# Unrounded fp32 outputs for eight query groups, and another order of the beginning, in a fused attention and two-MLP kernel

**Trace summary.** One profiled execution on the slowest core, in us unless ns is written; L12 is line 12 of the kernel. 1 busy time (PEld: TensorE's weight loads), 2 busy tenths in 40 slices (PEclk: granted clock), 3 DMA queues, 4 the chain that ended last, 5 costly groups with the idle time before them and its releaser, 6 DMA issues.

```text
span 990.8 us, 17131 instructions
## 1 busy us (share of the span) xinstructions
PE 978.1 (99%) x6378; PEld 910.1 (92%) x6378; DVE 494.7 (50%) x1260; ACT 418.3 (42%) x1017; POOL 236.3 (24%) x312
## 2 busy tenths in 40 slices
PE   7999999999999999999999999999999999999998
PEld 3666899999999999999999999999999999999997
DVE  6788877777777777535567532112112112112211
ACT  4677766566666666434335433113112113112111
POOL 7568665344344434163000000000000000000000
PEclk9999999999999999999999999999999999999999
DMA  8533412222222220031022201001001001001001
GB/s 321 174 141 107 159 50 78 77 77 76 78 71 77 77 78 13 2 97 32 2 71 101 85 1 33 1 1 33 0 0 32 0 0 32 0 0 32 0 0 32
DMA packets 26379, 55.47 MB, mean 56 GB/s; under 512 B 2637, under 2 KB 11981, under 8 KB 26313
## 3 DMA queue, kind: packets, MB, share of 16 engines
q1 hardware_dynamic: 26056, 53.91, 16.7%
q10 hardware_dynamic: 256, 0.70, 0.2%
HBM read 45.30 MB, written 4.87 MB: 51 GB/s over the span
## 4 chain that ended last, share of the span: by engine, by line
PE 94%; DVE 2%; POOL 1%; DMA 1%; issue 1%; ACT 1%; SPq 0%; POOLq 0%; DVEq 0%; ACTq 0%
PE ps L648 30%; PE ps L581 20%; PE ps L658 15%; PE ps L596 10%; PE ps L511 4%; PE ps L560 4%; PE ps L497 4%; PE ps L536 3%; PE ps L527 2%; PE ps L489 2%; PE ps L541 1%; DVE xs L960 1%; DMA wout<-w_out 0%; PE ps L614 0%; POOL wtile L410 0%
## 5 line engine op out<-in xcount | busy, mean ns | idle before, releaser
L648 PE MATMUL ps<-xc,wtile 128*128 128x384 f32 x1728 | 311.1, 336 | 0.0
L648 PEld LDWEIGHTS ps<-xc,wtile 128*128 128x128 f32 x1728 | 301.6, 188 | 5.1
L581 PE MATMUL ps<-xs,wtile 128*128 128x256 f32 x1728 | 226.7, 283 | 0.1
L581 PEld LDWEIGHTS ps<-xs,wtile 128*128 128x128 f32 x1728 | 213.5, 189 | 1.6 <-DVE xs L960 0.3
L1080 DVE TENSOR_TENSOR prod_c<-ps,prod_c 128x384 f32<-128x384 f32 x72 | 40.2, 558 | 293.2 <-PE ps L648 293.2
L658 PE MATMUL ps<-wod,uc 128*128 128x512 f32 x648 | 160.6, 393 | 0.0
L658 PEld LDWEIGHTS ps<-wod,uc 128*128 128x128 f32 x648 | 120.5, 188 | 23.6 <-DVE uc L1083 1.3
L405 POOL TENSOR_SCALAR probs<-probs,row_inv 128x128 f32<-128x128 f32 (+2 forms) x144 | 81.4, 577 | 189.8 <-DVE row_inv L917 189.5
L596 PE MATMUL ps<-us,w 128*128 128x256 f32 x864 | 115.8, 283 | 0.9 <-DVE us L1014 0.9
L699 ACT ACTIVATE probs<-probs,row_min 128x128 f32<-128x128 f32 (+2 forms) x144 | 83.9, 583 | 67.8 <-DVE row_min L907 66.7
L851 ACT ACTIVATE prod_c<-ps 128x384 f32<-128x384 f32 x72 | 35.4, 492 | 180.4 <-PE ps L648 180.4
(11 more groups left out here) (82 smaller groups left out, 1033.0 us busy)
## 6 DMA issues: line engine op xcount, KB each, us to landing
qk_raw<-qk SPq DMA_DIRECT2D x31, 608.0 KB, 3.9
w_raw<-w_gv SPq DMA_DIRECT2D x12, 512.0 KB, 3.2
v_raw<-v_l SPq DMA_DIRECT2D x16, 320.0 KB, 4.3
out<-act_T SPq DMA_DIRECT2D x18, 256.0 KB, 2.7
kb<-ka SPq DMA_DIRECT2D x30, 144.0 KB, 2.3
w_raw<-w SPq DMA_DIRECT2D x8, 512.0 KB, 5.4
w3T<-w3t SPq DMA_DIRECT2D x7, 512.0 KB, 6.0
wo_raw<-wo SPq DMA_DIRECT2D x12, 256.0 KB, 2.7
```

The source lines that it names most:

```text
L581: mm = pe.matmul(ps[:, up_bank(n), j * CB:(j + 1) * CB], up_w(t, a, j, kt), xs[:, c % 2, b, kt, :], start=(kt == 0 and x == 0), stop=(kt = ...
L648: mm = pe.matmul(ps[:, slot + j, 0:CC], up_w(t, a, j, kt), xc[:, b, kt, :], start=(kt == 0 and x == 0), stop=(kt == KT - 1 and x == 2))
```

**Old kernel.**

| | before |
|---|---|
| median of 3 runs | 993.08 us (992.85 to 993.34) |
| profiled execution, its own time | 992.57 us |
| its span in the trace | 990.8 us |
| TensorE busy | 978.1 us (99%) |
| VectorE, ScalarE, GpSimd busy | 494.7, 418.3, 236.3 us |
| granted TensorE clock in the 40 slices | 9 (nine tenths or more) in each |
| chain that ended last, by engine | PE 94%, DVE 2%, POOL 1%, DMA 1%, issue 1%, ACT 1% |

**Computes.**

```python
scores = q @ k.T / 8 + (cum[:, None] - cum[None, :])     # cum = cumsum(log(clip(f, 1e-4, 1)))
scores = where(causal, -1e9, scores); scores -= max(scores)
attn = exp(scores); attn = attn / (sum(attn) + 1e-9)
x = attn @ v                                             # heads side by side: 2304 x 512
x = ((x @ w1) * (x @ w2) @ w3) @ w_out                   # 512 -> 1024 -> 1024 -> 512
xn = x / sqrt(mean(x * x) + 1e-6) * rms_g
out = (silu(xn @ w_gate) * (xn @ w_val)) @ moe2_w_out    # 512 -> 1536 -> 512
```

**Modification.** In the first four pairs, the slots of query tiles 0 and 1 (8 of 80 slots) are "plain": the transposed weights are copied once, as fp32, and multiplied as fp32 with a copy of v that is not split (two matmuls, of 256 and 128 columns, instead of three of 256); the low part and the two additions of VectorE drop out there, and ScalarE's copy of the output is its final value. GpSimd makes the copy of v for these pairs. The copy has zero columns so that the output of each head lands on its own 64 partitions. The waits count only what is still made.

At the beginning, seven dummy fp32 matmuls of 128 columns run first; w_out is loaded in eight parts, head 0's q and k move from ScalarE's DMA queue to behind w_out's sixth part, and head 1's behind v and w3's second tile. Four pieces instead of three stand before slot 0, two each in slots 0 and 1, and 24 are spread over slots 2 to 22. The second copy of k for heads 0 and 1 moves from GpSimd to ScalarE, and head 1's first copy of k behind the first normalisation. The addition of 1e-9 to the row sums moves from VectorE to ScalarE, in every slot.

```diff
+    def plain(s):
+        return s < 5 * BATCH_PAIRS and s % 5 in (0, 3)
     def w34_pieces(s):
-        if s < 0:
-            return range(3)
-        return range(3 + s * 29 // B_SLOT, 3 + (s + 1) * 29 // B_SLOT) if s < B_SLOT else range(0)
+        def done(s):
+            return (0, 4, 6, 8)[s + 2] if s < 2 else 8 + (s - 1) * 24 // (B_SLOT - 2)
+        return range(done(s - 1), done(s)) if s < B_SLOT else range(0)
...
+            def load_wout(fb):
+                sp.dma_start(wout[:, fb, :], w_out[fb * P:(fb + 1) * P, :]).then_inc(wout_in[fb], 16)
             sp.dma_start(first[:, 0:2 * P], w3t[0, :, 0:2 * P]).then_inc(w3_first, 16)
-            sp.dma_start(wout[:, 0, :], w_out[0:P, :]).then_inc(wout_first, 16)
-            sp.dma_start(wout[:, 1, :], w_out[P:2 * P, :]).then_inc(wout_in[0], 16)
-            sp.dma_start(first[:, 2 * P:FT * P], w3t[0, :, 2 * P:FT * P]).then_inc(w3_in[0], 16)
+            load_wout(0)
             load_wout(1)
+            sp.dma_start(first[:, 2 * P:4 * P], w3t[0, :, 2 * P:4 * P]).then_inc(w3_second, 16)
             load_wout(2)
+            load_wout(3)
+            sp.dma_start(first[:, 4 * P:FT * P], w3t[0, :, 4 * P:FT * P]).then_inc(w3_in[0], 16)
+            load_wout(4)
+            load_wout(5)
+            load_qk(0)
+            load_wout(6)
+            load_wout(7)
+            load_w3(1)
+            load_v(0)
             load_qk(1)
-            load_v(0)
+            load_w3(2)
...
             def pair_v(p):
+                if p < BATCH_PAIRS:
+                    dst = v_plain[:, p % 2, :, :].rearrange("p k (x n) -> p k x n", x=3)[:, :, 0::2, :]
+                    pool.tensor_copy(dst, v_raw[:, :, :, :]).then_inc(v_copied, 1)
...
             def probs_v(s):
+                if plain(s):
+                    side = grp // 3
+                    for kt in range(2):
+                        mm = pe.matmul(ps[:, o_bank(s), kt * P:256], v_plain[:, p % 2, kt, 64 * side:64 * side + P],
+                                       pT_plain[:, s % 2, HI, kt * 256 + kt * P:kt * 256 + 256],
+                                       start=(kt == 0), stop=(kt == 1), skip_group_check=True)
+                    mm.then_inc(o_ps, 1)
+                    return
...
+            pe.wait_ge(ones_set, 1)
+            for _ in range(7):
+                pe.matmul(ps[:, SC, 0:P], ones[:, :], ones[:, :], start=True, stop=True)
             for w in w34_pieces(-1):
                 w34_piece(w)
...
+            def k_copy(h):
+                act.wait_ge(qk_in[h], 16)
+                act.activation(kb[0:64, h, :], qk_raw[0:64, h, QW:QW + S], ACT.Copy).then_inc(k_twice, 1)
+            def add_eps(s):
+                act.activation(row_inv[:, c0:c0 + n], row_sum[:, c0:c0 + n], ACT.Identity,
+                               bias=eps_col[:, 1:2]).then_inc(summed_eps, 1)
...
-            act.dma_start(qk_raw[:, 0, :], qk[0]).then_inc(qk_in[0], 16)
...
             def invert_sums(s):
-                dve.wait_ge(expd, units_to(s))
-                dve.tensor_scalar(inv, total, 1e-9, None, ALU.add).then_inc(summed_eps, 1)
                 dve.wait_ge(summed_eps, s + 1)
                 dve.reciprocal(inv, inv).then_inc(inv_ready, 1)
             def pT_lo_part(s):
+                if plain(s):
+                    return
...
             def add_o(s):
+                if plain(s):
+                    return
```

More of the change, by code:

```diff
@@ L46, in evacs_to, with plain_to, sums_to, lows_to @@
         return EVACS_PAIR * (s // 5) + FIRST_EVAC[s % 5] + (2 if s % 5 == 2 else 1)
+    def plain(s):
+        return s < 5 * BATCH_PAIRS and s % 5 in (0, 3)
+    def plain_to(s):
+        return sum(plain(x) for x in range(s + 1))
+    def sums_to(s):
+        return evacs_to(s) - plain_to(s)
+    def lows_to(s):
+        return units_to(s) - 2 * plain_to(s)
     def free_after(h):
@@ L128, in fused_kernel @@
         g_col, _ = at("g_col", [P, KT], F32)
-        eps_col, _ = at("eps_col", [P, 1], F32)
+        eps_col, _ = at("eps_col", [P, 2], F32)
         row_min, _ = at("row_min", [P, 4], F32)
@@ L133, in fused_kernel @@
         LATE = place[0]
-        xs, _ = at("xs", [P, 2, 2, KT, CB], F32R)
+        xs, XS_PLACE = at("xs", [P, 2, 2, KT, CB], F32R)
         us, _ = at("us", [P, 2, 2, CB], F32R)
@@ L146, in fused_kernel @@
         probs, _ = at("probs", [P, 2, 896], F32)
-        pT, _ = at("pT", [P, 2, 2, 1024], F32R)
+        pT, PT_AT = at("pT", [P, 2, 2, 1024], F32R)
+        pT_plain, _ = at("pT_plain", [P, 2, 2, 1024], F32, PT_AT)
+        v_plain, _ = at("v_plain", [P, 2, 5, 3 * D], F32, XS_PLACE)
         assert place[0] <= nc.sbuf_usable_end, place[0]
@@ L179, in fused_kernel @@
         padded, clipped = sem("padded"), sem("clipped")
-        warm = sem("warm")
+        warm, ones_set, eps_set = sem("warm"), sem("ones_set"), sem("eps_set")
         f_in, logged, summed, parted, cum_saved = (sem(n) for n in ("f_in", "logged", "summed", "parted", "cum_saved"))
@@ L190, in fused_kernel @@
         v_hi, v_ready = sem("v_hi"), sem("v_ready")
+        v_zero, v_copied = sem("v_zero"), sem("v_copied")
         score_ps, biased, expd = sem("score_ps"), sem("biased"), sem("expd")
@@ L195, in fused_kernel @@
         o_ps, o_copied, x_part, x_ready = sem("o_ps"), sem("o_copied"), sem("x_part"), sem("x_ready")
-        wout_first = sem("wout_first")
-        wout_in = [sem(f"wout_in{i}") for i in range(4)]
-        w3_first = sem("w3_first")
+        wout_in = [sem(f"wout_in{i}") for i in range(FT)]
+        w3_first, w3_second = sem("w3_first"), sem("w3_second")
         w3_in = [sem(f"w3_in{i}") for i in range(FT)]
@@ L238, in o_bank @@
             return U if s % 2 == 1 and s < B_SLOT - 3 else O
-        def o_free(s):
-            return evacs_to(s - 2 if s < B_SLOT - 2 else s - 1)
         def v_parts(x):
@@ L246, in v_parts, with pT_place @@
             return hi[:, :, 0::3, :], hi[:, :, 1:3, :]
-        def pT_place(s, i, part):
+        def pT_place(s, i, part, pT=pT):
             t, _, _, _ = unit_place(s, i)
@@ L265, in load_qk @@
                     sp.wait_ge(k_ready, h - 1)
+                if 2 <= h < 4:
+                    sp.wait_ge(k_twice, h - 1)
                 sp.dma_start(qk_raw[:, h % 2, :], qk[h]).then_inc(qk_in[h % 2], 16)
@@ L284, in load_w3 @@
                 sp.dma_start(w3T[n][:, :, :].rearrange("p f n -> p (f n)"), w3t[n]).then_inc(w3_in[n], 16)
-            def load_wout(i):
-                sp.dma_start(wout[:, 2 * i:2 * i + 2, :],
-                             w_out[2 * i * P:(2 * i + 2) * P, :].rearrange("(i p) n -> p i n", p=P)).then_inc(wout_in[i], 16)
+            def load_wout(fb):
+                sp.dma_start(wout[:, fb, :], w_out[fb * P:(fb + 1) * P, :]).then_inc(wout_in[fb], 16)
             def load_w12(t):
@@ L308, in _ @@
                              cum_parts[1:2, part, :].bitcast(F32)).then_inc(cum_in[1], 16)
-            load_wout(3)
-            load_w3(1)
             sp.dma_start(cum_dram.rearrange("h a s -> h (a s)"),
@@ L320, in _ @@
                     load_v(p + 1)
-                if s < FT - 2:
-                    load_w3(s + 2)
+                if s < FT - 3:
+                    load_w3(s + 3)
                 if s == 2:
@@ L373, in head_k @@
                 pool.wait_ge(k_hi, h + 1)
-                if h < 2:
-                    pool.tensor_copy(kb[0:64, side, :], raw[0:64, :]).then_inc(k_twice, 1)
-                    pool.wait_ge(k_twice, h + 1)
             def head_k_lo(h, s=-1):
@@ L391, in pair_v @@
                     pool.wait_ge(o_ps, 5 * (p - 1))
+                if p < BATCH_PAIRS:
+                    dst = v_plain[:, p % 2, :, :].rearrange("p k (x n) -> p k x n", x=3)[:, :, 0::2, :]
+                    pool.tensor_copy(dst, v_raw[:, :, :, :]).then_inc(v_copied, 1)
+                    pool.wait_ge(v_copied, p + 1)
                 hi, lo = v_parts(vv[:, p % 2, :, :])
@@ L432, in _ @@
             pool.wait_ge(consts, 4)
+            pool.memset(eps_col[:, 1:2], 1e-9).then_inc(eps_set, 1)
             head_k(0)
             head_k_lo(0)
-            head_k(1)
+            pool.memset(v_plain[:, :, :, D:2 * D], 0.0).then_inc(v_zero, 1)
+            pool.wait_ge(v_zero, 1)
             pair_v(0)
@@ L440, in _ @@
                 normalise(s)
+                if s == 0:
+                    head_k(1)
                 if grp == 0:
@@ L453, in _ @@
                 if s == 0:
-                    pool.memset(ones[:, :], 1.0).then_inc(consts, 1)
-                    pool.memset(eps_col[:, :], 1e-6).then_inc(consts, 1)
+                    pool.memset(eps_col[:, 0:1], 1e-6).then_inc(consts, 1)
             for j in range(FT2):
@@ L470, in scores @@
                     pe.wait_ge(padded, 3 if s == 0 else 7)
+                if s in (0, 2):
+                    pe.wait_ge(k_twice, s // 2 + 1)
                 if grp == 0:
@@ L499, in scores, with parts_wait @@
                     mm.then_inc(score_ps, 1)
+            def parts_wait(s):
```

(61 more changed lines are left out.)

**Estimate beforehand.** The prediction took TensorE to bound the kernel: 993.1 us, less 4.6 for the beginning, plus 2.3 for unrounded outputs and 0.2 for GpSimd, gave 991.0 us, range 989.5 to 992.7 us.

**After the run.** The edit hardly moved the run time (+0.47%).

The changed kernel takes 998.02 us (median of 5, 997.63 to 998.62) beside 993.01 us for the kernel before on the same chip: a ratio of 1.0047, 95% interval 1.0036 to 1.0059. It is slower by 5 us. Its profiled execution took 997.91 us with a span of 996.1 us, 5.3 us more than the span before.

The account below looks back on a forecast made before the run.

Parts of the forecast that it names:

- the new beginning: Start of the kernel: four pieces and scores 0 done at about 12.5 us instead of 17.13, gaining 4.6 us (3.6 to 5.4).
- the unrounded outputs: Eight slots of the first four pairs: two fp32 products replace three rounded ones, costing TensorE 2.3 us in all.
- The failed step: From 15.15 us on: the chain stays on TensorE, so its losses at the beginning and columns streamed set the end.
- waits on GpSimd: Four pairs with one more copy of v: 0.2 us allowed, GpSimd being tight only from 75 to 100 us.
- the 9 us: Before scores 0: head 0's q and k, now loaded later, were expected at about 9 us.
- The columns: Each of eight slots: 384 fp32 columns take 0.64 us, 0.28 us more than three rounded products of 256.
- GpSimd's third copy of v: First four pairs: one more copy of v, at most one in GpSimd's tight stretch; 0.2 us allowed.
- The dummy products: Start of the kernel: seven products warm TensorE while data is in flight; pieces start at an estimated 4.3 us.
- The way to the other side: Late q and k end scores 0 near 15.5 us, gain 1.6 us, GpSimd waits 1.2 us: near 995 us; slower 0.06.

**Why the prediction was wrong.**

**Main cause.** What the new beginning gains on TensorE is lost again, and more, in waits for the other engines. Attention runs in 80 slots, one for each group of query tiles, and TensorE runs pieces of the product w3 @ w_out between the steps of the first 23. The change moved three of these pieces out of slots 2 to 22, where they covered the chain of a slot (scores, mask, exponential, inverted sum, normalising, transposes), and at the same time made that chain longer by moving the addition of 1e-9 to ScalarE. The chain is then waited for: 5.45 us between slots 2 and 34, by the starts of the slots in the traces before and after, less what the moved pieces and the slower outputs account for. With the pieces spread as before and all else as changed, these waits are gone (-0.2 us); that kernel took 997.41 us all the same, because it comes to slot 2 5.1 us worse off. With only the new beginning in place, no unrounded output and the addition on VectorE, they are 4.1 us. With 5.16 us of useless matmuls added to these slots of the changed kernel, its time is 999.2 us and not 1003. With the addition put back on VectorE alone, the waits were 2.9 us and the kernel took 995.36 us, 2.7 us less: the addition nearly doubles the waits.

**By whole runs** (medians) the 5 us divide so: the new beginning alone makes 994.35 us of 992.9, 1.45 us slower (0.1 to 2.0) where 4.6 us faster was forecast; the addition on ScalarE adds 2.0 us to it (996.30 us), where nothing was forecast; the unrounded outputs add the last 1.7 us, where 2.3 us were forecast. In another order, outputs before addition, the shares are 1.0 and 2.7 us.

**The sum that was measured:** 2.1 us gained by slot 2, 2.3 us lost by the unrounded outputs' columns, 5.45 us lost by waits, 5.6 us in all at slot 34; the spans differ by 5.3 us, the medians by 5.0 us.

**The failed step** was that what TensorE loses at the beginning, and the columns it streams, set the end, with 0.2 us allowed for waits on GpSimd. It was read from a chain of waits said to stay on TensorE from 15.15 us on, and from rows without idle time. The chain of the kernel before stays there only until 68.63 us; from there to 88.65 us, and again for 3.4 us from 106.3 and for 5.4 us from 111.6 us, it lies on ScalarE, VectorE and GpSimd while TensorE's pieces fill the time. There a gain of TensorE alone can't reach the end, and of the 5.45 us of waits 2.4 us fall in slots 12 to 15. That no row shows TensorE idle held for a kernel with 27 pieces in slots 2 to 22, against 24 now; it doesn't say how much of that work could leave before the other engines end last. The prediction booked the early pieces as a gain and didn't ask what had stood in their place. It also gave the addition on ScalarE no price at all: as a row it is 0.29 us, but the inverted sums of each slot, and so its normalising, wait for it.

**The beginning was mis-sized too.** A gain of 4.6 us was forecast, from the first head's q and k at about 9 us and the end of four pieces by 12.1 us. q and k landed at 11.5 us, the last part of w_out at 12.3 us, the pieces ended at 14.3 us, and the scores of slot 0 at 15.3 us: 1.8 us ahead of the point that the kernel before had reached with the same work at 17.13 us, and 2.1 us by slot 2. For the 9 us the prediction gave no working. From 2 to 12 us the kernel moved 333 GB/s, the kernel before 373; the six runs with these loads moved 325 to 352, and at 352 q and k still landed at 11.4 us, so the rate alone doesn't make them late. And the gain is only that of the moved pieces: with the pieces spread as before the same loads leave TensorE idle for 3.53 us and then at half its clock until 21 us, and slot 2 comes 2.9 us later than in the kernel before.

In the kernel before, head 0's q and k were on ScalarE's queue and took 4.8 us to land; behind six parts of w_out on the one queue they took 6.47 us from an issue 3.8 us later. The Trainium skill, "DMA: Bandwidth & Descriptors", section "Queues, rings and completion order", says that each row of queues has a ring on each of the 16 engines, and that an engine takes turns between the rows it has work for. The trace agrees as far as it goes: on a queue of their own q and k landed at 5.95 us, between parts of the weights issued about when they were (5.37 and 6.61 us); behind the weights they landed after all that had been issued before them.

**What was right.** The columns: 0.28 us for each of eight slots was forecast, 0.29 us measured, 2.3 us in sum. The rows show 384 fp32 columns in 0.65 us against 768 rounded ones in 0.36 us, 3.6 times as long for a column. The Trainium skill, "FP8 and Floating Point Precision", section "TensorE Precision Notes", counts four passes for true fp32; the ratio fits that if a rounded column takes one, and no run here counts passes. With all outputs rounded again the kernel took 996.30 us, only 1.7 us less, since the waits grew by 0.7 us. GpSimd's third copy of v was rightly held to be cheap: without it the waits didn't shrink. The dummy products did what was expected: the first pieces ran at full rate.

The way to the other side that the prediction named, 995 us, came nearer: scores of slot 0 ending near 15.5 us, and waits behind them. But it put 1.2 us of waits where 5.45 came, and on a fuller GpSimd, which was no fuller (21.43 of 25 us busy from 75 to 100 us, 21.98 before).

**What to carry to other kernels.**

Work on the busiest engine that stands between the links of a chain is also that chain's cover. Before it is moved to an idle stretch, take the time from one link to the next without it; if the other engines need longer than what remains, the gain at the one place is given back at the other. A small instruction moved to an engine that has room can still lengthen a chain by its latency in every pass: here a row of 0.29 us cost 2.0 to 2.7 us where cover was short and about 0.5 us where it was not. And a high busy share of one engine doesn't say that it sets the end: follow the chain of waits over the whole stretch in which a gain has to last.

**What the runs showed of the hardware.**

In the kernel before, the first records of the pieces started 853 to 994 ns apart until 11.03 us and about 430 ns apart from 11.5 us on; single ones took up to 1,193 ns. The view of stretches prints a granted clock of 1.00 there, but the trace has no entry of the clock before 11.11 us, and its first one is the full level. So a stretch ahead of the first entry reads as full though TensorE ran at half its pace. With the dummy products the first entry stands at 4.17 us and no record of a piece took over 697 ns up to 20 us; in the run of the new beginning alone it stood at 7.15 us, so the dummy products don't always end the slow stretch before the first piece. A later fall does show: after TensorE had been idle from 11.03 us on, the clock fell to 0.50 at 14.15 us, and it rose again at 20.98 us, after 6.4 us of work. The Trainium skill, "TensorE: Matmul & The Clock Gate", part 1, says that the slower level is the default and that activity releases it. The record times and the entries agree.
